# Output matmuls of a SwiGLU kernel: each half of the array alternates between two PSUM banks

### What does this kernel compute?

```python
w = softmax(weight_gen, axis=-1)                       # (4, 4096, 8, 7)
x = einsum('bshk,bskhg->bshg', w, windows_of_7(x_pad)) # (16384, 192)
xn = x / sqrt(mean(x * x) + 1e-06) * rms_g
g, val = xn @ w_gate, xn @ w_val                       # (16384, 1536)
out = (g * sigmoid(g) * val) @ w_out                   # (16384, 192)
```

### What was edited?

A run now has two halves instead of four turns. Within one, each half of the array has two banks and goes from one to the other from matmul to matmul: two 384-wide pairs, then two 192-wide pairs, for each of the two blocks. Between the first and the second half of the run the array halves swap their pairs of banks. `bank_left` becomes two semaphores, one for each half of the array, and the first matmul into a bank after a swap waits until the other half's last matmul there is done. The last run of the kernel is no longer split by block (`project_last` goes), and both parts of the last eviction wait for all of its matmuls.

```diff
-        bank_left = sem("bank_left")
+        bank_left = [sem("bank_left0"), sem("bank_left1")]
...
-            def project_blocks(turn, gs, k):
-
-                if not (isinstance(turn, int) and turn < 2):
-
-                    pe.wait_ge(bank_left, 2 * (turn - 1))
-                for g in gs:
+            def project_half(T, f, k):
+
+                before = J * (FB // 2 * T + f // 2) + 2 * k
+                for g in (f, f + 1):
                     for part in range(2):
-                        for m in range(2):
-                            j = 2 * (k % 2) + (k // 2 + m) % 2
-                            rows, cols = slice(m * DB, (m + 1) * DB), slice(j * P, (j + 1) * P)
-                            if part == 0:
-                                nc.tensor.matmul(out_ps[:, j, 0:2 * D], h_hi[rows, g % HB, cols],
-                                                 wo[rows, g, :, :].rearrange("p a d -> p (a d)"),
-                                                 start=(g == 0 and k < 2), stop=False, skip_group_check=True)
-                            else:
-                                mm = nc.tensor.matmul(out_ps[:, j, 0:D], h_lo[rows, g % HB, cols], wo[rows, g, 0, :],
-                                                      start=False, stop=(g == FB - 1 and k >= 2), skip_group_check=True)
-                                if g == gs[-1]:
-                                    mm.then_inc(bank_left, 1)
-
-            def project_last():
-
-                for n, g in enumerate((FB - 2, FB - 1)):
-                    pe.wait_ge(h_lo_done, FB * (TILES - 1) + g + 1)
-                    for k in range(J):
-                        project_blocks(2 * FB * TILES - J + n * J + k, (g,), k)
+                        for i in range(2):
+                            for m in range(2):
+                                j = 2 * ((k + m) % 2) + i
+                                rows, cols = slice(m * DB, (m + 1) * DB), slice(j * P, (j + 1) * P)
+                                if g == f and part == 0 and not (isinstance(T, int) and before == 0):
+
+                                    pe.wait_ge(bank_left[1 - m], before - 1 + i)
+                                if part == 0:
+                                    nc.tensor.matmul(out_ps[:, j, 0:2 * D], h_hi[rows, g % HB, cols],
+                                                     wo[rows, g, :, :].rearrange("p a d -> p (a d)"),
+                                                     start=(g == 0 and k == 0), stop=False, skip_group_check=True)
+                                else:
+                                    mm = nc.tensor.matmul(out_ps[:, j, 0:D], h_lo[rows, g % HB, cols], wo[rows, g, 0, :],
+                                                          start=False, stop=(g == FB - 1 and k == 1), skip_group_check=True)
+                                    if g == f + 1:
+                                        mm.then_inc(bank_left[m], 1)
 
             def project(T, f, turned=None):
 
                 pe.wait_ge(h_lo_done, FB * T + f + 2)
-                for k in range(J):
-                    project_blocks(2 * FB * T + 2 * f + k, (f, f + 1), k)
+                for k in range(2):
+                    project_half(T, f, k)
...
             tile(TILES - 1, 1, last=True)
-            project_last()
+            project(TILES - 1, FB - 2)
```

More of the change, by code:

```diff
@@ L556, in out_low @@
             def out_low(T):
-                act.wait_ge(bank_left, J * FB * (T + 1))
+                for m in range(2):
+                    act.wait_ge(bank_left[m], J * FB // 2 * (T + 1))
                 nc.scalar.activation(out_part, out_ps[:, :, D:2 * D], ACT.Copy).then_inc(out_part_done, 1)
@@ L590, in tile @@
                         if not (first and f < HB):
-                            act.wait_ge(bank_left, 2 * J * (FB // 2 * T + (f - 2) // 2))
+                            for m in range(2):
+                                act.wait_ge(bank_left[m], J * (FB // 2 * T + (f - 2) // 2))
                         nc.scalar.activation(h_hi[:, f % HB, :], h[:, f % 2, :], ACT.Copy).then_inc(h_hi_done, 1)
@@ L613, in _ @@
             for n, js in enumerate(LAST_BANKS):
-                act.wait_ge(bank_left, J * FB * TILES + 6 + 2 * n)
+                for m in range(2):
+                    act.wait_ge(bank_left[m], J * FB // 2 * TILES)
                 nc.scalar.activation(out_part[:, js, :], out_ps[:, js, D:2 * D], ACT.Copy).then_inc(out_part_done, 1)
@@ L861, in tile @@
                         dve.wait_ge(h_done, FB * T + f + 1)
-                        dve.wait_ge(bank_left, 2 * J * (FB // 2 * T + (f - 2) // 2))
+                        for m in range(2):
+                            dve.wait_ge(bank_left[m], J * (FB // 2 * T + (f - 2) // 2))
                         nc.vector.tensor_copy(h_hi[:, f % HB, :], h[:, f % 2, :]).then_inc(h_hi_done, 1)
```

### What does the profiler show before the change?

One profiled execution on the slowest core, in us unless ns is written; L12 is line 12 of the kernel. 1 busy time (PEld: TensorE's weight loads), 2 busy tenths in 40 slices (PEclk: granted clock), 3 DMA queues, 4 the chain that ended last, 5 costly groups with the idle time before them and its releaser, 6 DMA issues.

```text
span 1254.2 us, 31964 instructions
## 1 busy us (share of the span) xinstructions
PE 1244.8 (99%) x13201; PEld 1191.8 (95%) x13201; DVE 1009.5 (80%) x1501; ACT 624.7 (50%) x1264; POOL 47.3 (4%) x79
## 2 busy tenths in 40 slices
PE   8999999999999999999999999999999999999998
PEld 7998999999999999999999999999999999999998
DVE  7999988888888887888787787877887878888643
ACT  5555554545545555444564445544444454455543
POOL 2000000000000000000000000000000000000000
PEclk9999999999999999999999999999999999999999
DMA  9112223423443323433233434234433234341230
GB/s 292 47 45 62 80 59 93 117 78 100 109 108 90 107 83 105 111 96 104 78 101 108 109 89 113 78 102 114 108 90 98 83 106 108 91 119 42 75 76 14
DMA packets 71301, 118.73 MB, mean 95 GB/s; under 512 B 7613, under 2 KB 51006, under 8 KB 71034
## 3 DMA queue, kind: packets, MB, share of 16 engines
q1 hardware_dynamic: 70412, 114.92, 33.7%
q10 hardware_dynamic: 750, 1.81, 0.5%
HBM read 80.53 MB, written 33.82 MB: 91 GB/s over the span
## 4 chain that ended last, share of the span: by engine, by line
PE 93%; DVE 4%; issue 1%; ACT 1%; POOL 0%; DMA 0%; DVEq 0%; ACTq 0%
PE up_ps L985 59%; PE out_ps L1027 22%; PE out_ps L1031 10%; DVE h L834 1%; DVE prod L263 1%; PE out_ps L907 1%; DVE y L265 1%; DVE h_lo L865 1%; ACT xn L477 0%; DMA taps<-in_weight_gen 0%; DVE w_lo L702 0%; ACT xn L504 0%; ACT h_hi L593 0%; DVE wo L709 0%; DVE xn L687 0%
## 5 line engine op out<-in xcount | busy, mean ns | idle before, releaser
L985 PE MATMUL up_ps<-xT,w_hi 64*128 64x512 f32 x4608 | 784.5, 389 | 0.7 <-DVE h L834 0.5
L985 PEld LDWEIGHTS up_ps<-xT,w_hi 64*128 64x128 f32 x4608 | 495.3, 184 | 30.1 <-issue 1.8
L985 PE MATMUL up_ps<-xT,w_lo 64*128 64x512 f32 x2304 | 481.9, 388 | 0.0
L1027 PE MATMUL out_ps<-wo,h_hi 64*128 64x384 f32 x3072 | 452.4, 353 | 0.2 <-DVE h_lo L865 0.2
L593 ACT ACTIVATE h_hi<-h 128x512 fp32r<-128x512 f32 x380 | 240.4, 633 | 402.1 <-DVE h L834 402.1
L1031 PE MATMUL out_ps<-wo,h_lo 64*128 64x192 f32 x3072 | 425.0, 247 | 0.0
L834 DVE TENSOR_TENSOR h<-up_ps,silu 128x512 f32<-128x512 f32 x384 | 263.9, 687 | 184.1 <-ACT silu L574 182.3
L1031 PEld LDWEIGHTS out_ps<-wo,h_lo 64*128 64x128 f32 x3072 | 334.5, 187 | 2.4
L1027 PEld LDWEIGHTS out_ps<-wo,h_hi 64*128 64x128 f32 x3072 | 329.4, 184 | 3.5 <-issue 0.5
L574 ACT ACTIVATE silu<-up_ps 128x512 f32<-128x512 f32 x384 | 226.9, 591 | 176.3 <-PE up_ps L985 172.6
L865 DVE TENSOR_TENSOR h_lo<-h,h_hi 128x512 fp32r<-128x512 f32 x384 | 262.2, 683 | 23.1 <-ACT h_hi L593 22.3
(11 more groups left out here) (94 smaller groups left out, 271.9 us busy)
## 6 DMA issues: line engine op xcount, KB each, us to landing
xT<-x_turned SPq DMA_DIRECT2D x162, 256.0 KB, 5.0
x_buf<-in_x SPq DMA_DIRECT2D x30, 960.0 KB, 4.8
x_turned<-raw SPq DMA_DIRECT2D x216, 96.0 KB, 2.0
result<-last SPq DMA_DIRECT2D x31, 384.0 KB, 2.4
taps<-in_weight_gen SPq DMA_DIRECT2D x1, 3136.0 KB, 15.9
xT<-xT SPq DMA_DIRECT2D x9, 256.0 KB, 3.8
raw<-in_moe_w_val ACTq DMA_DIRECT2D x6, 192.0 KB, 8.7
raw<-in_moe_w_gate SPq DMA_DIRECT2D x6, 192.0 KB, 8.4
```

Of the source, the lines that this page charges most:

```text
L985: mm = nc.tensor.matmul(ps[:, banks, :], w[rows, s, cols], xT[rows, t, s, part, :], start=(at == 0), stop=ends)
L1027: nc.tensor.matmul(out_ps[:, j, 0:2 * D], h_hi[rows, g % HB, cols], wo[rows, g, :, :].rearrange("p a d -> p (a d)"), start=(g == 0 and k < ...
```

### What were the times without the change?

| what | value |
|---|---|
| median of 3 runs | 1255.88 us (1254.93 to 1256.29) |
| profiled execution, own time | 1256.02 us |
| its span | 1254.2 us |
| granted TensorE clock | 0.999 of full speed |
| TensorE busy | 99% of the span |
| VectorE, ScalarE busy | 80%, 50% |
| output matmuls (L1027, L1031) in the chain that ended last | 22%, 10% |
| hidden matmuls (L985) in that chain | 59% |

### What happened to the run time?

Run time went up by 4.2%.

The changed kernel takes 1307.86 us (median of 5 runs, 1306.85 to 1308.52) against 1255.0 us before (median of 5 runs): 52.9 us more, a ratio of 1.0416 (95% interval 1.0404 to 1.0428). The profiled execution has a span of 1306.1 us at a granted clock of 0.998, against 0.999 before, so the clock is not what changed.

What follows compares the result with a forecast made beforehand. TensorE, busy 99% of the span, was taken to bound the kernel. 1255.9 + 33 (swap stall) + 1 (end), less a little for hidden parts, gave 1288 us; range 1270 to 1299 us.

Steps and rivals of the forecast that it cites:

- no gain from alternating: Output runs: 0.284 us cycle against 0.240 for its columns is the short pair's lag, not the bank's; nothing back.
- the stall at the swap: Mid-run swap: first pair starts 0.37 us after the first short pair, not 0.20; about 0.17 us times 192, 33 us.
- the second wait of the swap is hidden: Mid-run swap: the second bank's wait is hidden behind a 384-wide pair.
- no wait at the start of a run: Swap at the start of a run: the banks were left long before.
- the number of short pairs and loads: Output runs: the change keeps as many short pairs and loads, so nothing was expected back.
- the end: Kernel end: loses its split by block and two-stage eviction, about 1 us more.
- The strongest other way: Output runs: 0.044 us a cycle is bank cost, all eight vanish, 0.35 against 0.17 us; about 1222 us; faster 0.08.

Runs made afterwards that it cites:

- the kernel before with exchanged turns: Kernel before, turns reordered so the halves exchange banks twice a run with nothing in between, a wait at each exchange: 1378.5 us in one run.

### Why was the prediction right in direction and too small?

**The cause.** The changed kernel lost 52.9 us, 1307.86 against 1255.0 us. The main cause is the wait at the swap: in each of 192 output runs a half of the array enters a bank that the other half has left only one 192-wide pair ago (a pair is one matmul of each half; 192-wide is short, 384-wide is wide). With the swap and its waits taken out and everything else of the change kept, the kernel took 1262.27 us, 45.6 us less than the changed kernel. With the swap kept, but one wide and one short pair between leaving and entering, it took 1266.31 us. The other 6 us (1262.27 against 1256.22 us of the kernel before, run beside it) come from the order of the matmuls that the alternation brings, two short pairs in a row: put alone into the kernel before, this order took 1261.92 us against 1255.39 us. The change of banks itself costs nothing and gives nothing. With two short pairs in a row the run took 2.262 us and the hidden matmuls behind it 4.138 us, whether a half changed its bank at each matmul or stayed in it.

**Right: no gain from alternating.** A wide and a short pair in turn take 0.284 us, 0.044 us more than their columns need. The prediction said that this belongs to the short matmuls, whose following weights cannot be loaded in time, and not to the bank. The two kernels with the same 2.262 us show that the bank has no part in it. The detail behind it was misread, though: the pair behind a short one was said to take 0.39 instead of 0.36 us because its second half starts 0.03 us late. In the kernel that changes banks after every two matmuls the halves start 3 ns apart, and the same step is there: the first wide pair of a run takes 0.33 us and the one behind a short pair 0.36 us (605.71 and 605.97). The rows fit a wait of both halves for their weights: that load starts 0.08 us ahead of its matmul (605.89 and 605.97), and a load needs 0.11 us, as is shown below. This is 0.03 of the 0.044 us. The rest is not taken apart by any run: also the first wide pair of a run is followed only after 0.17 us (605.71 to 605.88), and 384 columns at 2.4 GHz need 0.16.

**Wrong in size: the stall at the swap.** The prediction had 0.17 us a run, 33 us in all: a held load starting 0.34 us after the short pair that releases it, and its matmul 0.03 us later. The held load did start 0.34 us after that pair. The step that failed is what comes next: the matmul was taken as running at its usual speed from its start, because only starts were compared. In the trace of the changed kernel the matmul is recorded as starting with its load, at 606.17 us, so the start lost is 0.14 us rather than 0.17; but its weights come in while it is already counted as running, and the two wide pairs take 0.46 us (606.17 to 606.63) where they take 0.37 us away from the swap. That is 0.09 us more, 0.23 us a run in all. Times 192 it is 27 us for the start and 17 us for the load, together about 44 us, close to the 45.6 us that taking out the swap gave back. The 0.46 us add up: 0.11 us for a load and the 0.35 us that two wide pairs take at the start of a run, where their weights are in (604.91 to 605.26).

The kernel before held this price already. In its last output run the load held until 1249.57 us is followed by a wide pair of 0.41 us, and the next pair, which the prediction did not use, starts here:

```profile
1249.85 0.26 PE L1031 MATMUL out_ps<-wo,h_lo 64*128 64x192 f32 x2
```

From the releasing pair (1249.23) to this one it is 0.62 us: 0.34 to the load, 0.11 for the load, 0.17 for the wide pair. In the order of the change two short pairs and the wide one behind them take 0.40 us without a wait, so that 0.22 us a run, 42 us in all, could have been read from it. At the other places a load starts ahead of its matmul, behind the matmul before it; a wait that sits on the load takes that cover away, so the load's own time has to be added to the wait.

The trace agrees in the time from load to load: behind a held load the next load of the same half starts 0.11 us later (602.10 to 602.21 in the kernel before with exchanged turns), though the record of one load lasts 0.18 us. The same page of the Trainium skill says under "Architectural detail: the array is 16× 32×32, not 1× 128×128" that a matmul can begin before its weight load completes. The records agree as to the start, 606.17 us for both, but the two wide pairs behind the held load took 0.09 us longer, so the early start saved nothing.

**Right: the second wait of the swap is hidden, and no wait at the start of a run.** From 606.63 us on the steps of the changed kernel are 0.20 and 0.37 us again, and between the hidden matmuls and a run no step is lengthened: the short pairs start 0.35 us after the run does (604.91 to 605.26), as they do in the kernel without any of these waits.

**Missing: two short pairs in a row.** The prediction kept the number of short pairs and loads, and so their cost. But the order changed too. With this order alone the run grows by 0.011 us (2.251 to 2.262) and the hidden matmuls behind it by 0.022 us (4.116 to 4.138), 6 us in all over the kernel. In the hidden matmuls the first pairs follow each other more slowly than the usual 227 ns: in the kernel before this ends with the third pair, with this order with the seventh, at mostly 231 to 236 ns. In the changed kernel it reaches the tenth pair, and 4.153 us. Why the hidden pairs are still slow so long after the run is not settled. That the order brings it, and not the bank, is shown by the run with the order alone.

**Right: the end.** The prediction had 1 us for the lost split of the last run. From the start of the last run but one to the end the trace has 8.7 us before (1245.48 to 1254.2) and 10.0 us after (1296.13 to 1306.1). Two swaps are 0.5 us of that; the rest is put down to the lost split by subtraction, as no run tried it alone.

**The strongest other way** was that the bank costs the 0.044 us of each cycle of a wide and a short pair, and that alternating gives it back, 1222 us. It falls with the kernel without the swap, which alternates freely and is still 6 us slower than before.

### What carries over to other kernels?

Ahead of a change of the order in which shared banks are visited, count for each wait how much work lies between the last matmul of the other half and the first of this one. Here 0.34 us from the start of that last matmul to the load, plus 0.11 us for the load itself, had to be covered; one short pair between did not cover it and cost 0.23 us a run, one wide and one short pair left 0.05 us. Where a wait sits on a weight load, price it up to the end of the stretch that it delays and not to the next start, since the load loses its cover as well. Keep short matmuls apart, each with a long one behind it, when every one needs new weights: two in a row cost 6 us here.

### What did the runs show of the hardware that was not expected?

The page of the profile counts almost none of the stall as idle: 0.9 us before the wide output matmuls of the changed kernel, though about 44 us are lost at the swap. The wait got a row of its own (122.1 us, 383 times) only where no pair lay between release and wait.

A half that adds into one bank four times in a row is as fast as one that changes banks each time: 2.262 us a run in both.

After a run that ends on two short pairs, the first pair of 512-wide matmuls is followed after 0.25 us, as before, but then six to nine more follow at 231 to 236 ns with few exceptions before the usual 227 ns are reached; in the kernel before it was two, and in the one that changes banks after every two matmuls none. What carries over was not tried.
